# A fused linear-attention and expert kernel: state keys made one unit earlier, weight low parts later

### Which function is being tuned?

```python
for t in range(S):
    cur = np.einsum('bhd,bhe->bhde', u[None] * kt, vt)
    y[:, :, t] = np.einsum('bhd,bhde->bhe', rt, state + cur)
    state = w[None, :, :, None] * state + np.einsum('bhd,bhe->bhde', kt, vt)
...
p = domain_probs / (domain_probs.sum(-1, keepdims=True) + 1e-09)
for e in range(E):
    h = np.maximum(x @ w1[e], 0.0)
    out += p[:, e:e + 1] * (h @ w2[e])
...
h = x @ w_in
g = np.where(h > 0.0, h, alpha * (np.exp(np.minimum(h, 0.0)) - 1.0))
return (g @ w_out).astype(np.float32)
```

### Which lines change?

The keys for the states of unit v+1 are made by POOL behind the values of unit v, instead of behind the products of unit v+1. Three of the eight first low parts of weights (units 2, 4 and 6 of the weights) are made one unit later. DVE takes unit 4 in another order: its mask and states come ahead of three levels of unit 5; in unit 0 the dots come ahead of the states. The second matmul of the bonus rows stands ahead of the transposes. Queries and keys of a unit come by one load. ACT zeroes one block ahead of its first loads, from `am`, and the first mask waits for that.

```diff
-WLO_UNIT = [3, 4, 4, 5, 5, 6, 6, 7]
+WLO_UNIT = [3, 4, 5, 5, 6, 6, 7, 7]
...
-                sp.dma_start(kT[b], k_t[v]).then_inc(rk_in[b], 16)
-                sp.dma_start(rT[b], r_t[v]).then_inc(rk_in[b], 16)
+                sp.dma_start(rkT[b], rk_t[v]).then_inc(rk_in[b], 16)
...
             keys_for_states(0)
+            wait(pool, nat_in[home(1)], 48 * loads(1))
+            keys_for_states(1)
             for v in range(1, NU):
                 products(v)
-                keys_for_states(v)
                 queries_for_states(v)
                 values(v)
+                if v + 1 < NU:
+                    wait(pool, nat_in[home(v + 1)], 48 * loads(v + 1))
+                    keys_for_states(v + 1)
...
                     dve.wait_ge(lmask_got, 16)
+                    dve.wait_ge(zeroed, 1)
...
                 if u == 0:
                     level(1, 3)
                     level(1, 4)
+                    dots(1)
...
-                dots(u + 1)
+                if u:
+                    dots(u + 1)
...
-                level(u + 2, 2)
-            level(LAG + 1, 3)
-            level(LAG + 1, 4)
+                if u < LAG - 1:
+                    level(u + 2, 2)
...
+                if u == LAG:
+                    low_step(j)
+                    dots(u + 1)
+                    for l in range(2, NL):
+                        level(u + 1, l)
+                    levels(u + 2)
+                    low_step(j + 1)
+                    continue
...
+            def zero_rows(b, p):
+                to = nat[b][p:p + HS, K_BEFORE:, :].rearrange("p a s -> p (a s)")
+                return to.rearrange("p (i n) -> p i n", n=P)
+
+            act.wait_ge(warm, 1)
+            nc.scalar.copy(zero_rows(FRONT, 0), am[0:HS, 0, 0:P].unsqueeze(
+                1).broadcast_to([HS, 2 * CW // P, P])).then_inc(zeroed, 1)
             for to, rows in nat_parts(0):
                 act.dma_start(to, rows).then_inc(nat_in[0], 16)
...
-            pe.matmul(psH2[1][:, 0:D2], ones, un_row[:, 0:D2], start=True, stop=True).then_inc(un_mm, 1)
+            pe.matmul(psW2[1][:, 0:D2], ones, un_row[:, 0:D2], start=True, stop=True).then_inc(un_mm, 1)
+            pe.matmul(psH2[1][:, D2:GP * D2], ones, un_row[:, D2:], start=True, stop=True,
+                      skip_group_check=True).then_inc(un_mm, 1)
             pe.wait_ge(ident_got, 16)
             pe.wait_ge(pr2_done, 2)
...
             mm.then_inc(tr_mm, 1)
-            pe.matmul(psH2[1][:, D2:GP * D2], ones, un_row[:, D2:], start=True, stop=True,
-                      skip_group_check=True).then_inc(un_mm, 1)
```

More of the change, by code:

```diff
@@ L1 @@
 from contextlib import ExitStack
+import itertools
 import concourse.bass as bass
@@ L100, in before, with build @@
     return None if v < EARLY else v - 2 if v >= EARLY + 2 else v - EARLY
-def build(nc, r_t, k_t, nat_rows, v_l, w_t, u_row, dp, w_units, ident_in, lmask_in, out):
+def build(nc, rk_t, nat_rows, v_l, w_t, u_row, dp, w_units, ident_in, lmask_in, out):
     p_scratch = nc.dram_tensor("p_scratch", [E * (TOK // P), P], F32, kind="Internal").ap()
@@ L159, in build @@
         rT = [a[:, 0:TW] for a in rkT]
-        kT = [a[:, TW:2 * TW] for a in rkT]
         nat = [region(5 * CW) for _ in range(2)] + [acc[:, 5 * CW * i:5 * CW * (i + 1)] for i in range(EARLY - 2)]
@@ L473, in queries_for_states @@
                 b, g = v % 2, v % GP
-                wait(pool, rk_in[home(v)], 32 * loads(v))
+                wait(pool, rk_in[home(v)], 16 * loads(v))
                 if v >= 2:
@@ L532, in level @@
                 if l == 0:
-                    dve.wait_ge(rk_in[home(v)], 32 * loads(v))
+                    dve.wait_ge(rk_in[home(v)], 16 * loads(v))
                 ins = nc.vector.tensor_tensor(qk[:, b, :, l, :].rearrange("p k (m h) -> p k m h", h=n // 2),
@@ L823, in _ @@
             act.wait_ge(un_mm, 1)
-            nc.scalar.copy(un[:, 0, :], psH2[1][:, 0:D2]).then_inc(un_done, 1)
+            nc.scalar.copy(un[:, 0, :], psW2[1][:, 0:D2]).then_inc(un_done, 1)
             act.wait_ge(table, TABLES)
@@ L833, in _ @@
             nc.scalar.copy(un[:, 1:, :].rearrange("p i d -> p (i d)"), psH2[1][:, D2:GP * D2]).then_inc(un_done, 1)
[L834 to L839, removed]
+            for b, p in list(itertools.product(range(FRONT, EARLY), range(0, P, SC)))[1:]:
+                nc.scalar.mul(zero_rows(b, p), ident[p:p + HS, :].unsqueeze(1).broadcast_to([HS, 2 * CW // P, P]),
+                              0.0).then_inc(zeroed, 1)
             for u in range(KS):
@@ L1067, in _ @@
                         pe.wait_ge(pn_done, 1)
+                        pe.wait_ge(un_done, 1)
                         update(0)
@@ L1118, in _ @@
                     tile(G, i, G == E)
-_ARGS = ["r_t", "k_t", "rows", "v_l", "w_t", "u_row", "dp", "w_units", "ident", "lmask"]
+_ARGS = ["rk_t", "rows", "v_l", "w_t", "u_row", "dp", "w_units", "ident", "lmask"]
 def kernel(r, k, v, w, u, moe_domain_probs, moe_w1, moe_w2, moe2_w_in, moe2_w_out):
@@ L1159 @@
     arrays = {
-        "r_t": channels(r), "k_t": channels(k),
+        "rk_t": np.concatenate([channels(r), channels(k)], axis=2),
         "rows": np.concatenate([tokens(r), tokens(k), tokens(v)], axis=2),
```

### Where does the old version spend its time?

One profiled execution on the slowest core, in us unless ns is written; L12 is line 12 of the kernel. 1 busy time (PEld: TensorE's weight loads), 2 busy tenths in 40 slices (PEclk: granted clock), 3 DMA queues, 4 the chain that ended last, 5 costly groups with the idle time before them and its releaser, 6 DMA issues.

```text
span 684.6 us, 14484 instructions
## 1 busy us (share of the span) xinstructions
PE 667.7 (98%) x5749; PEld 570.5 (83%) x5749; DVE 324.7 (47%) x652; ACT 175.9 (26%) x310; POOL 196.3 (29%) x246
## 2 busy tenths in 40 slices
PE   7689999999999999999999999999999999999997
PEld 5588999999988888888888888888888887888886
DVE  6868687775221323333231513232655455645454
ACT  3231111111331112411112311214432234323231
POOL 7997675763340002600003500005400004300000
PEclk9999999999999999999999999999999999999999
DMA  8775555451540000310001400002300002001001
GB/s 248 194 257 177 179 148 150 120 147 36 191 133 1 0 0 23 125 36 0 0 0 46 138 0 0 0 0 73 111 1 0 0 0 92 1 0 46 30 16 46
DMA packets 26255, 47.33 MB, mean 69 GB/s; under 512 B 4145, under 2 KB 15586, under 8 KB 26082
## 3 DMA queue, kind: packets, MB, share of 16 engines
q1 hardware_dynamic: 25970, 46.30, 22.1%
q10 hardware_dynamic: 240, 0.39, 0.2%
HBM read 43.12 MB, written 2.38 MB: 66 GB/s over the span
## 4 chain that ended last, share of the span: by engine, by line
PE 88%; POOL 4%; issue 2%; DVE 2%; DMA 2%; ACT 1%; SPq 0%; POOLq 0%; DVEq 0%
PE psW L898 10%; PE psW L899 10%; PE psW L900 10%; PE psYH L899 8%; PE psYH L900 8%; PE psYH L898 8%; PE psAB L899 6%; PE psAB L900 6%; PE psAB L898 6%; PE psH L899 4%; PE psH L900 4%; PE psH L898 4%; POOL w_lo L443 2%; PE psAB L934 2%; PE psYH L968 1%
## 5 line engine op out<-in xcount | busy, mean ns | idle before, releaser
L443 POOL TENSOR_TENSOR w_lo<-raw,w_hi 128x768 fp32r<-128x768 f32 x48 | 90.3, 1896 | 349.3 <-ACT w_hi L783 349.3
L898 PE MATMUL psW<-h_hi,w_hi 128*128 128x512 f32 (+1 forms) x384 | 136.6, 356 | 0.5 <-DVE h_lo L751 0.4
L900 PE MATMUL psW<-h_hi,w_lo 128*128 128x512 f32 (+1 forms) x384 | 134.1, 349 | 0.0
L899 PE MATMUL psW<-h_lo,w_hi 128*128 128x512 f32 (+1 forms) x384 | 134.1, 349 | 0.0
L898 PEld LDWEIGHTS psW<-h_hi,w_hi 128*128 128x128 f32 x384 | 72.5, 189 | 12.6 <-issue 0.9
L900 PEld LDWEIGHTS psW<-h_hi,w_lo 128*128 128x128 f32 x384 | 72.6, 189 | 9.3
L899 PEld LDWEIGHTS psW<-h_lo,w_hi 128*128 128x128 f32 x384 | 72.6, 189 | 9.2
L708 DVE SCALAR_TENSOR_TENSOR h_lo<-psAB,h_hi 128x512 fp32r<-128x512 f32 x36 | 24.9, 692 | 101.3 <-ACT h_hi L805 101.3
L900 PE MATMUL psAB<-x,w_lo 128*128 x180 | 70.0, 389 | 0.0
L898 PE MATMUL psAB<-x,w_hi 128*128 x180 | 70.0, 389 | 0.0
L899 PE MATMUL psAB<-x,w_hi 128*128 x180 | 70.0, 389 | 0.0
(11 more groups left out here) (127 smaller groups left out, 1089.2 us busy)
## 6 DMA issues: line engine op xcount, KB each, us to landing
raw<-in_w_units SPq DMA_DIRECT2D x48, 384.0 KB, 3.0
arena<-in_rows SPq DMA_DIRECT2D x19, 288.0 KB, 2.9
arena<-in_v_l SPq DMA_DIRECT2D x20, 240.0 KB, 3.6
arena<-p_scratch SPq DMA_DIRECT2D x1, 2304.0 KB, 10.1
out<-acc SPq DMA_DIRECT2D x9, 256.0 KB, 2.1
arena<-in_k_t SPq DMA_DIRECT2D x20, 112.0 KB, 2.3
arena<-in_r_t SPq DMA_DIRECT2D x20, 112.0 KB, 3.1
arena<-in_rows SPq DMA_DIRECT2D x38, 48.0 KB, 3.0
```

The costliest lines, as they stand in the source:

```text
L443: nc.gpsimd.tensor_tensor(w_lo[:, f, :], raw[:, f % RAW, :], w_hi[:, f, :].bitcast(F32), ALU.subtract).then_inc(w_done, 1)
L898: pe.matmul(o, a_hi, b_hi, start=start, stop=False, skip_group_check=True)
L899: pe.matmul(o, a_hi, b_lo, start=False, stop=False, skip_group_check=True)
L900: return pe.matmul(o, a_lo, b_hi, start=False, stop=stop, skip_group_check=True)
```

### How fast was the old version?

| what | before |
|---|---|
| median of 3 runs | 686.4 us (685.76 to 690.04) |
| profiled execution, its own time | 686.53 us |
| its span in the profile | 684.6 us |
| PE busy | 667.7 us (98%) |
| POOL busy | 196.3 us (29%) |
| DVE busy | 324.7 us (47%) |
| ACT busy | 175.9 us (26%) |
| granted TensorE clock | 1.00 throughout |

### Faster or slower?

New time over old: 1.0121, so slower.

The change made the kernel slower: 694.8 us (median of 4 runs, 692.89 to 697.83) against 686.43 us (median of 4, 685.76 to 690.04). The ratio is 1.0121, with a 95% interval of 1.0075 to 1.0168. The profiled execution took 697.83 us, the longest of the four, so its trace shows somewhat more loss (a span of 695.9 us against 684.6) than the median has.

What follows compares the result with a forecast made beforehand. The prediction took PE as never idle from 72 to 540 us, so only the first 66 us could change. Gains of 1.0 + 0.2 us, with 0 for the front, gave 1.2 us less: 685.2 us, between 683.2 and 687.0.

Steps and rivals of the forecast that it cites:

- The waits of PE for keys: From 24 us on, PE waits three times for state keys, 3.0 us together; keys a unit sooner take these away.
- POOL's work up to the last low part: In the first 66 us, POOL's work was to stay the same plus one key product, with POOL hardly idle.
- PE will next wait for low parts: Released by the keys, PE waits for low parts instead; most of the 3.0 us taken back by unit 7.
- The sum: 1.0 + 0.2, so 1.2 us less, kept to the end because PE is saturated behind the front.
- The front is a wash: Bonus matmul's 1.32 us leaves the scores' path; table load and zeroing delay unit 0 perhaps 1.8 us; counted 0 ± 0.7.
- A gain of 1.0 us in units 7 and 8: Between updates at 51.62 and 66.21 us, two units took 14.6 us against PE's own 13.6: about 1.0 us gained.
- 0.2 us for the rest: DVE's new order in unit 4 and the single load: a few tenths more, entered as 0.2 us.
- The strongest way to the other side: Late first rows push front and POOL's chain back 1.8 us, low parts eat the keys' gain: about 687.8 us.

### Why was the prediction wrong?

The forecast was 685.2 us in a range of 683.2 to 687.0 us, and no change beyond 1%; measured were 694.8 us, 8.4 us more than before. The main cause: POOL makes the keys of the next unit ahead of the low parts of the weights, and for unit 6 it has to wait there for that unit's rows, 3.40 us in the changed kernel's trace. PE then runs out of low parts in unit 5, stands 3.1 us, and works the next 6 us or so at half clock: 5.9 us lost in one unit. POOL's part of the change put alone into the kernel before cost 6.5 us (693.31 against 686.77 us); the same with keys sooner only up to unit 5, whose rows are loaded early, cost nothing (687.5 against 687.36 us). That the earlier keys from unit 6 on cost the time is thus shown by runs. That they do it by the wait ahead of the low parts is read from the changed kernel's trace; the trace with POOL's part alone had waits for low parts of only 2.8 us in all, and with the low parts put ahead of the wait the kernel still took 691.14 us, so a part of the way is open.

- **The waits of PE for keys, 3.0 us, go away.** Right in itself: the trace after has none.
- **"POOL's work up to the last low part stays what it was, plus one key product, and POOL hardly idles."** This is the step that failed. It counted POOL's busy time and not its waits. The key product needs the rows of the next unit, and in the changed kernel POOL stood 3.40 us for those of unit 6, with two low parts behind it. The trace of the kernel before had what it takes to see this: the rows of unit 6 were asked for from 34.04 us on, loads of rows issued between 30 and 45 us took 4.6 to 4.9 us to land in the median, and POOL was through with the values of unit 5 at 37.65 us. By estimate from these, keys made there would have waited until 38.6 us or later. The product of unit 6, behind two low parts, came at 41.19 us and did not wait.
- **PE will next wait for low parts, and these take most of the gain back.** The right engine and the right tile, with the wrong size and unit: most of 3.0 us was to be taken back, by unit 7. With POOL's part alone PE did wait 1.85 us in unit 7; in the changed kernel the wait was 3.1 us, in unit 5, as much as the whole 3.0 us that the keys could give, and the clock's loss on top.
- **The price of a stand.** The sum took microseconds of waiting as microseconds of time. In unit 5 a stand of 3.1 us became 5.9 us of delay, because the granted clock fell to 0.50 until about 50.5 us. Over all runs the mean clock was 0.996 before and 0.988 after; 0.008 of 694.8 us is 5.6 us that PE's clock didn't give, an upper estimate of its share in the 8.4 us, since part of the low clock falls into time in which PE waits.
- **The front is a wash, 0 give or take 0.7 us.** Mis-sized, by the run that tests it. With the keys put back the kernel still took 2.4 us more than before, and with the zeroing ahead of the first loads put back too it took 686.85 us against 687.36 us. So the zeroing and the late first rows cost some 2.8 us (0.6 to 5.1 us by the two intervals), and the gain of the bonus matmul did not make up for them. How they cost it is not shown: in the changed kernel's trace PE begins its first transposes at 10.61 us against 10.84 us before, a wash up to there, since the scores came 2.0 us sooner and PE stood 1.7 us for the values. That the first rows come 1.8 us late was forecast, and 1.84 us were measured (POOL's first product at 7.17 against 5.33 us), but the match is luck: table load and copy were to delay the loads by their whole length, while the issue came 0.8 us later and the landing took 1.0 us longer.
- **A gain of 1.0 us in units 7 and 8, and 0.2 us for the rest.** The trace has a gain of this kind: the lateness of the changed kernel fell by 0.9 us between the scores of unit 6 and those of unit 12 (8.0 to 7.2 us), where the kernel before waited twice for keys. It is far smaller than the loss ahead of it. As for the rest, without the keys and the zeroing the change (one load, DVE's order, the bonus matmul, the later low parts) gives a ratio of 0.9993, with an interval of 0.9971 to 1.0014: no measurable difference.
- **The strongest way to the other side, 687.8 us,** named both halves, late rows in the front and low parts that eat the keys' gain, but not the wait of the keys nor the clock.

The two parts add up: 6.5 us for POOL's part alone, 2.4 us for all but the earlier keys, 8.9 us together against the 8.4 measured, within the noise of each. Of the 11.3 us in the profiled execution, another 3.5 us arose in unit 12, where PE stood 1.93 us for nothing that the trace names and then ran at a low clock. Such a stand was seen there in three of the eight kernels' profiled executions, one of them that of the kernel that took no longer than before, so it isn't put down to the change.

### What carries over to other kernels?

Moving an operation to an earlier place in an in-order engine moves its waits too, and everything behind it inherits them; before moving it, look in the trace for when its inputs land, not only for how long the engine is busy. Here the first buffers were filled in time and the first reused one was not, so the move cost nothing up to unit 5 and some 6 us with the units from 6 on. A wait does harm only by what stands behind it: from unit 9 on POOL waited for rows as long as before, and the trace shows no wait of PE for POOL there. Count a stand of PE at more than its length where the granted clock falls after it. Look also at what an engine does before its first loads: a table load and a copy put ahead of them made their first use 1.84 us later.

### What did the runs show that was not expected?

- PE stood at the same matmul in seven of the eight kernels, after the 22nd of the 40 `output` matmuls of unit 1, for 1.10 us before and 1.55 to 2.66 us in the others, whatever time it reached it (16.0 to 18.1 us). The trace gives no releaser but "issue". Before and after:

```profile
18.77 0.44 PE L968 MATMUL psYH<-am,arena 64*48 64x64 f32 x17 [1.10 <-issue]
```
```profile
20.62 0.69 PE L986 MATMUL psYH<-am,arena 64*48 64x64 f32 x17 [2.56 <-issue]
```

  The DMA engines were full around then (a share of 1.00 at 18 to 20 us in the trace after). The Trainium skill (Runtime: NRT & Kernel Launch, section "Instruction fetch mechanics") says that an engine fetches its instructions in blocks over a DMA queue of its own, at a cost that is mostly hidden. A block that is late behind data would fit the fixed place, but no run here shows that this is the cause; if it is, the cost was not hidden, at up to 2.7 us. The kernel with POOL's part alone had no such stand.
- The same stand cost differently. In unit 12 PE stood 1.93 us in the changed kernel, and the clock fell; with keys sooner only up to unit 5 it stood as long at the same place, and the clock stayed, as it did with POOL's part alone after 2.48 us there. In all three, a wait of POOL for rows ended 0.05 to 0.3 us after PE's stand (97.77 us against 97.72 us in the changed kernel); before, POOL waited there too, until 90.28 us, and PE did not stand. The changed kernel, then the one with keys sooner up to unit 5:

```profile
96.00:98.00 2.00, 0.28 (x2) 1.00 0.71 235
98.00:100.00 2.00, 2.00 (x13) 0.59 0.62 207
100.00:102.00 2.00, 2.00 (x12) 0.56 0.12 14
```
```profile
88.00:90.00 2.00, 0.07 (x4) 1.00 0.65 177
90.00:92.00 2.00, 2.00 (x17) 1.00 0.86 287
```

- The rows of unit 6 landed 5.26 us after their last issue in the chain of the changed kernel, where loads of rows took 3.1 us in the median. With the rows put ahead of two weight loads the issue began 4.1 us sooner, the last of its three parts 2.3 us sooner, and the rows were used 2.6 us sooner.
- Two instructions of ACT put ahead of its first loads delayed the issue of these by 0.8 us and the first use of what they bring by 1.84 us.
